# Adding up a sequence's attention state on VectorE instead of through an identity matmul

### Which function is being tuned?

```python
for t in range(S):
    ar, ai = (a_re_n[:, :, t, :, None], a_im_n[:, :, t, :, None])
    new_re = ar * S_re - ai * S_im
    new_im = ar * S_im + ai * S_re
    kv = np.einsum('bhd,bhe->bhde', k[:, :, t], v[:, :, t])
    S_re, S_im = (new_re + kv, new_im)
    y[:, :, t] = np.einsum('bhd,bhde->bhe', q[:, :, t], S_re)
...
h = x @ w_in
g = np.where(pos, h, np.where(neg, 0.0, (h + beta) ** 2 / (4.0 * beta)))
return (g @ w_out).astype(np.float32)
...
return (silu * val @ w_out).astype(np.float32)
```

### Which lines change?

The state of a sequence is no longer carried into the PSUM group by a matmul with the identity. Each chunk's own contribution is made alone in PSUM, and VectorE copies it (first chunk of a sequence) or adds it to the state in SBUF. The ScalarE copy is gone. The tables of SyncE, VectorE and ScalarE are laid out anew.

```diff
@@ -187,17 +187,17 @@
 
 
 SP_PLAN = {
-    0: [("store", 1), ("q", 2)],
-    2: [("v", 1)],
-    3: [("qT", 1), ("kT", 1)],
-    4: [("store", 2), ("q", -3)],
-    6: [("y", 0)],
+    0: [("store", 1), ("v", 1), ("q", 2)],
+    1: [("kT", 1)],
+    2: [("qT", 1)],
+    4: [("q", -3), ("y", 0)],
+    5: [("store", 2)],
+    6: [("k", -3)],
     7: [("v", 2), ("kT", 2)],
-    9: [("y", 1)],
-    10: [("qT", 2)],
-    11: [("k", -3), ("y", 2), ("store", -3), ("qT", -3)],
-    14: [("kT", -3), ("v", -3)],
-    15: [("q", -2)],
+    10: [("qT", 2), ("y", 1), ("y", 2)],
+    11: [("store", -3), ("qT", -3)],
+    14: [("kT", -3)],
+    15: [("v", -3), ("q", -2)],
 }
 
 
@@ -205,21 +205,21 @@
 
 DVE_PLAN = [
     ["lo", ("carry",), ("block", 1), "g"],
-    [("block", 2), "lo", ("qk", 1), ("block", 3), "g"],
-    [("mask", 0, 0), ("block", 4), "lo", ("mask", 0, 1), ("block", 5), ("block", 6), "g"],
+    [("block", 2), "lo", ("block", 3), ("qk", 1), ("block", 4), "g"],
+    [("mask", 0, 0), "lo", ("mask", 0, 1), ("block", 5), ("block", 6), "g"],
+    ["lo", ("block", 7), "g"],
+    ["lo", ("qk", 2), "g", ("state", 0), ("block", 8), ("block", 9)],
+    [("block", 10), ("block", 11), "lo", ("block", 12), ("block", 13), "g", ("block", 14), ("mask", 1, 0)],
+    ["lo", ("mask", 1, 1), "g", ("block", 15)],
+    ["lo", ("totals",), ("level", 0), "g", ("level", 1), ("level", 2), ("xlo", 0), ("power_in",)],
+    ["lo", ("state", 1), ("level", 3), ("level", 4), "g", ("apply", 0)],
     ["lo", "g"],
-    ["lo", ("block", 7), ("block", 8), ("qk", 2), "g", ("block", 9)],
-    [("block", 10), ("block", 11), "lo", ("block", 12), "g"],
-    ["lo", ("mask", 1, 0), ("block", 13), "g", ("mask", 1, 1), ("block", 14), ("block", 15), ("totals",)],
-    ["lo", ("level", 0), "g", ("level", 1), ("xlo", 0)],
-    ["lo", ("level", 2), ("level", 3), ("level", 4), "g", ("power_in",), ("apply", 0)],
-    ["lo", ("mask", 2, 0), "g"],
-    [("apply", 1), "lo", ("mask", 2, 1), "g"],
+    [("apply", 1), ("xlo", 1), "lo", ("mask", 2, 0), "g", ("mask", 2, 1)],
     [("apply", 2), "lo", "g"],
-    [("scale", 0), "lo", ("power",), "g", ("scale", 1)],
-    ["lo", ("scale", 2), ("xlo", 1), ("invert", 0), "g", ("invert", 1)],
-    [("kk",), "lo", "g", ("qk", 0)],
-    ["lo", ("xlo", 2), ("normalise",), "g"],
+    [("scale", 0), "lo", ("power",), "g"],
+    [("scale", 1), ("state", 2), "lo", ("scale", 2), ("invert", 0), "g"],
+    [("invert", 1), ("kk",), "lo", ("qk", 0), "g"],
+    [("xlo", 2), "lo", ("normalise",), "g"],
 ]
 
 ACT_PLAN = [
@@ -227,18 +227,18 @@
     ["hi", ("kt", 0), "up"],
     ["hi", "up"],
     ["hi", "up"],
-    [("y", 0), "hi", "up"],
-    [("state", 0), ("kt", 1), ("a_load",), "hi", "up"],
-    ["hi", ("xhi", 0), "up"],
+    ["hi", ("y", 0), "up"],
+    [("kt", 1), "hi", "up"],
+    [("a_load",), "hi", "up"],
+    ["hi", "up", ("xhi", 0), ("squares",)],
+    [("y", 1), "hi", "up"],
+    [("root",), "hi", ("kt", 2), "up"],
+    [("inverse",), "hi", ("xhi", 1), "up", ("pow01",)],
+    ["hi", "up", ("pow2",)],
     ["hi", "up"],
-    [("squares",), "hi", ("y", 1), "up", ("state", 1), ("kt", 2)],
-    [("root",), "hi", "up"],
-    [("xhi", 1), "hi", ("inverse",), "up"],
-    ["hi", "up", ("pow01",)],
-    ["hi", ("pow2",), "up"],
     [("y", 2), "hi", ("pow_inverse",), "up"],
-    ["hi", "up", ("state", 2), ("xhi", 2)],
     ["hi", "up"],
+    [("xhi", 2), "hi", "up"],
 ]
 
 
@@ -460,13 +460,6 @@
             for b in range(2):
                 act.dma_start(yd[n % 2][:, 4 * b:4 * b + 4, :], y64[64 * b:64 * b + D, :, :]).then_inc(y_stored, 16)
 
-        def act_state(act, n):
-            if n % SEQ_CH == SEQ_CH - 1:
-                return
-            act.wait_ge(st_done, kt_count(n) + 1)
-            act.wait_ge(y_done, n + 1)
-            nc.scalar.activation(state[:, :], turn[1][0:D2, 0:E], ACT.Copy).then_inc(s_copied, 1)
-
         def act_x_hi(act, n):
             h, c = n // NCH, n % NCH
             act.wait_ge(xf_loaded, 16 * (n + 1))
@@ -500,8 +493,8 @@
 
         def act_piece(act, piece, moe, att, scan, ahead):
             kind = piece[0]
-            if kind in ("y", "state", "xhi") and att is not None:
-                {"y": act_y, "state": act_state, "xhi": act_x_hi}[kind](act, chunk(att, piece[1]))
+            if kind in ("y", "xhi") and att is not None:
+                {"y": act_y, "xhi": act_x_hi}[kind](act, chunk(att, piece[1]))
             if kind == "kt" and att is not None:
                 act_kt(act, chunk(att, piece[1]))
             if kind == "nim" and scan is not None:
@@ -687,6 +680,18 @@
             nc.vector.tensor_tensor(at[:, 4 * half:4 * half + 4, :], turn[half][:, :].rearrange("p (g t) -> p g t", g=4),
                                     wide(mask[:, :], 1, 4), ALU.mult).then_inc(at_done, 1)
 
+        def dve_state(dve, n):
+            if n % SEQ_CH == SEQ_CH - 1:
+                return
+            dve.wait_ge(st_done, kt_count(n) + 1)
+            if n % SEQ_CH == 0:
+                wait(dve, y_done, n)
+                nc.vector.tensor_copy(state[:, :], turn[1][0:D2, 0:E]).then_inc(s_copied, 1)
+            else:
+                dve.wait_ge(y_done, n + 1)
+                wait(dve, s_copied, kt_count(n))
+                nc.vector.tensor_tensor(state[:, :], state[:, :], turn[1][0:D2, 0:E], ALU.add).then_inc(s_copied, 1)
+
         def dve_x_lo(dve, n):
             h, c = n // NCH, n % NCH
             dve.wait_ge(x_hi_done, n + 1)
@@ -706,7 +711,7 @@
 
         def dve_piece(dve, piece, att, scan, ahead):
             kind, rest = piece[0], piece[1:]
-            if kind in ("qk", "mask", "xlo"):
+            if kind in ("qk", "mask", "xlo", "state"):
                 half = scan if kind == "qk" and rest[0] == 0 else att
                 if half is None:
                     return
@@ -715,6 +720,8 @@
                     dve_qk(dve, n)
                 elif kind == "mask":
                     dve_mask(dve, n, rest[1])
+                elif kind == "state":
+                    dve_state(dve, n)
                 else:
                     dve_x_lo(dve, n)
             elif kind in ("power_in", "scale", "normalise"):
@@ -796,18 +803,13 @@
 
             if n % SEQ_CH == SEQ_CH - 1:
                 return
-            first = n % SEQ_CH == 0
             pe.wait_ge(kt_copied, 2 * kt_count(n) + 2)
             pe.wait_ge(at_done, 2 * n + 2)
             pe.wait_ge(v_loaded[n % 2], 16 * (n // 2 + 1))
-            if not first:
-                pe.wait_ge(s_copied, kt_count(n))
-                nc.tensor.matmul(turn[1][0:D2, 0:E], ident[0:D2, 0:D2], state[:, :], start=True, stop=False,
-                                 skip_group_check=True)
             for head in range(H):
                 last = nc.tensor.matmul(turn[1][0:D2, head * D:(head + 1) * D], ktok[:, head, :],
                                         v[:, n % 2, head * D:(head + 1) * D],
-                                        start=(first and head == 0), stop=(head == H - 1), skip_group_check=True)
+                                        start=True, stop=True)
             last.then_inc(st_done, 1)
 
         def pe_up(pe, s, i):
```

### Where does the old version spend its time?

One profiled execution on the slowest core, in us unless ns is written; L12 is line 12 of the kernel. 1 busy time (PEld: TensorE's weight loads), 2 busy tenths in 40 slices (PEclk: granted clock), 3 DMA queues, 4 the chain that ended last, 5 costly groups with the idle time before them and its releaser, 6 DMA issues. The chain is left out here.

```text
span 1224.7 us, 15025 instructions
## 1 busy us (share of the span) xinstructions
PE 1032.6 (84%) x5864; PEld 923.3 (75%) x5864; DVE 676.7 (55%) x1187; ACT 532.2 (43%) x842; POOL 28.7 (2%) x28
## 2 busy tenths in 40 slices
PE   0036598898997989979989992999999999999996
PEld 0035598787997879879989991788888888888885
DVE  4978779688697886877733452233332423224221
ACT  4515356465574663744644663332323323232221
POOL 0000000000000000000000001300000000000000
PEclk9997699899999999989989996899999999999999
DMA  4265351533414425234151424101001010000000
GB/s 154 77 185 169 116 154 59 161 112 104 162 59 147 150 74 177 60 116 135 51 164 53 123 66 135 39 1 52 1 1 52 0 51 0 26 1 1 26 1 28
DMA packets 76471, 99.23 MB, mean 81 GB/s; under 512 B 4722, under 2 KB 60018, under 8 KB 75378
## 3 DMA queue, kind: packets, MB, share of 16 engines
q1 hardware_dynamic: 69266, 81.80, 22.1%
q10 hardware_dynamic: 7136, 16.52, 3.9%
HBM read 65.28 MB, written 33.03 MB: 80 GB/s over the span
## 5 line engine op out<-in xcount | busy, mean ns | idle before, releaser
L1208 DVE TENSOR_TENSOR s_silu<-s_silu,s_val 128x512 f32<-128x512 f32 x72 | 49.4, 687 | 235.1 <-PE s_val L1248 227.2
L272 PE MATMUL f_up<-f_x_hi,f_wi_hi 128*128 128x384 f32 x384 | 132.8, 346 | 16.9 <-DVE f_x_lo L694 16.9
L281 PE MATMUL f_acc<-f_g_hi,f_wo_hi 128*128 128x384 f32 x384 | 141.1, 367 | 4.0 <-DVE f_g_lo L704 4.0
L272 PE MATMUL f_up<-f_x_lo,f_wi_hi 128*128 128x384 f32 x384 | 131.7, 343 | 0.0
L281 PE MATMUL f_acc<-f_g_lo,f_wo_hi 128*128 128x384 f32 x384 | 131.2, 342 | 0.0
L272 PE MATMUL f_up<-f_x_hi,f_wi_lo 128*128 128x384 f32 x384 | 131.2, 342 | 0.0
L281 PE MATMUL f_acc<-f_g_hi,f_wo_lo 128*128 128x384 f32 x384 | 131.2, 342 | 0.0
L756 PE MATMUL f_turn<-f_ident,f_kT 96*128 96x96 f32 x160 | 23.5, 304 | 115.1 <-DMA f_kT<-kd 109.2
L699 DVE SCALAR_TENSOR_TENSOR f_ramp<-f_ramp,f_up 128x384 f32<-128x384 f32 x128 | 70.3, 549 | 90.9 <-ACT f_ramp L485 90.7
L482 ACT ACTIVATE f_ramp<-f_up,f_consts 128x384 f32<-128x384 f32 x128 | 73.7, 576 | 102.5 <-PE f_up L272 99.9
L1191 ACT ACTIVATE s_g_hi<-s_silu 128x512 fp32r<-128x512 f32 x72 | 45.5, 632 | 156.7 <-DVE s_silu L1208 156.7
(11 more groups left out here) (122 smaller groups left out, 2185.1 us busy)
## 6 DMA issues: line engine op xcount, KB each, us to landing
qd<-f_qpk SPq DMA_DIRECT2D x24, 384.0 KB, 2.8
kd<-f_kpk SPq DMA_DIRECT2D x24, 384.0 KB, 3.6
f_qT<-qd SPq DMA_DIRECT2D x24, 384.0 KB, 3.7
f_kT<-kd SPq DMA_DIRECT2D x24, 384.0 KB, 4.5
f_big<-aP ACTq DMA_DIRECT2D x6, 1152.0 KB, 7.5
f_kk<-kP SPq DMA_DIRECT2D x8, 576.0 KB, 5.5
f_qraw<-qP SPq DMA_DIRECT2D x24, 192.0 KB, 4.6
f_v<-vP SPq DMA_DIRECT2D x24, 192.0 KB, 4.5
```

The lines of the kernel that those rows point to most:

```text
L272: last = nc.tensor.matmul(dst, w[:, i, k, :], xs[:, k, :], start=(k == 0 and w is wi[0] and xs is x[0]), stop=(k == KT - 1 and w is wi[1]))
L281: last = nc.tensor.matmul(acc[k][:, :], w[:, i, k * P:(k + 1) * P], g[:, t % LAG, :], start=(i == 0 and w is wo[0] and g is g_hi), stop=(i ...
L1208: nc.vector.tensor_tensor(silu[:, i % LAG, :], silu[:, i % LAG, :], ps_val[i % 2][:, :], ALU.mult)\
```

### How fast was the old version?

| what | us |
|---|---|
| median of 3 runs | 1223.97 |
| the profiled execution, its own time | 1226.3 |
| its span in the trace | 1224.7 |
| TensorE busy (matmuls) | 1032.6 |
| VectorE busy | 676.7 |
| ScalarE busy | 532.2 |
| identity matmuls on the state (L805), 32 instructions | 13.5 |
| ScalarE copies of the state (L468), 20 instructions, median of one | 0.487 |
| TensorE idle before the kT transposes (L756), whole span | 115.1 |
| TensorE idle before the qT/kT product (L772), whole span | 12.2 |
| TensorE idle before the up matmuls (L272), for x_lo | 16.9 |
| busy from 380 to 460 us: TensorE, VectorE, ScalarE | 71.29, 62.60, 46.79 |

### Faster or slower?

Change in run time: -1.6%.

| | us |
|---|---|
| before, median of 4 runs | 1223.97 (1222.09 to 1224.36) |
| with the change, median of 4 runs | 1203.88 (1203.72 to 1206.78) |
| ratio | 0.9844, 95% interval 0.9826 to 0.9862 |
| the profiled execution with the change, its own time and its span | 1206.78 and 1205.2 |

A forecast was written before the change was run, and what follows sets the result against it. TensorE was taken to set the pace in the first phase, with a kT wait once a step behind VectorE's chain. Gains of 6.8 + 6 - 2 = 11 us gave 1213 us, range 1202 to 1226.

The forecast's parts named there:

- The matmuls: Identity matmuls on TensorE, 0.65 us each, two a step: three of four count over seven steps, 6.8 us off.
- New waits for the state: Transposes of chunks 1 and 2 wait for the state, which VectorE delivers after g: 2 us taken off the gain.
- The shorter chain: VectorE's chain to TensorE's kT wait, once a step, gets 0.85 us shorter in each of seven steps: 6 us off.
- The slow matmuls after the wait: TensorE after the kT wait: 0.52 us for 0.34, clock at half; expected to remain, over 3 us of wait left.
- the sum of 11 us: Whole gain forecast: 6.8 us of matmuls plus 6 us of shorter chain, less 2 us of new waits.
- The way to slower: VectorE lags in slots 4 and 8, transpositions wait about 1.5 us twice a step: 1234 us; chance of slower 0.17.

### Why was the prediction right on the direction and wrong on the sources?

**The main cause.** The 20.1 us come from two things. With the new tables, the identity matmul kept and the state copied by VectorE, the kernel took 1209.21 us beside 1222.93 for the kernel before, 13.7 us less. The changed arithmetic on top of that took it to 1203.88 us, 5.3 us less; with the tables of before the same arithmetic made the kernel 7.6 us slower (1230.51 us). The 1.1 us that 13.7 and 5.3 lack to 20.1 are the difference of the two medians of the kernel before, 1223.97 and 1222.93. The largest single part that was measured is one entry of the SyncE table: with the qT load of chunk 2 put ahead of the xf load of chunk 1, and nothing else changed, the kernel before ran in 1213.4 us, 9.5 us faster.

**The matmuls: right in mechanism.** The prediction took 6.8 us off for identity matmuls of 0.65 us, with those of slot 12 swallowed by the wait that follows. Fourteen of 0.65 us left the seven steps, 9.1 us. Comparing the kernel with the new tables that keeps the identity matmul with the one that doesn't: slot 8 lost the full 4.6 us, slot 4 only 1.3 of 2.6 us. Slot 12 lost 1.95 us, and the idle time of slots 15 and 0 rose by 2.0 us. VectorE starts the q and k products of chunk 0 12.0 us after the up matmuls of slot 12 with or without that matmul (in one of six steps 13.1 us with it). So those three were swallowed, as said. In all the arithmetic is worth 5.3 us by the medians.

**New waits for the state: right in sum, by luck.** It took off 2 us for transposes that wait for VectorE. With the change those waits are 1.0 us in slot 4 (six of seven of them 0.13 us or less). Another 1.2 us are a wait that it did not name, in slot 9 for the copies of the transposed k, a ScalarE job that is late because two table loads and a square root stand ahead of it.

**The shorter chain: mis-sized, and not where it was looked for.** The prediction counted 0.85 us off TensorE's wait for kT in each of seven steps, 6 us. With the new tables and the identity matmul kept, the kT wait of the step boundary did not shrink: 31.9 us in slot 0 for 31.6 before. What fell is the idle time of slot 15, the waits for g_lo and x_lo, from 11.2 to 7.7 us, so that the two slots together lost 3.2 us. The products start 12.0 us after the up matmuls of slot 12, for 12.5 before in four of six steps, so the chain is 0.5 us shorter there and not 0.85. With the change VectorE has less to do on it but waits for ScalarE instead, from 150 to 740 us, before and with the change:

```profile
DVE f_big L657 <- ACT f_y_sb L442: 1.2, 1, 1.2
```

```profile
DVE f_big L650 <- ACT f_y_sb L442: 3.0, 4, 1.7
```

From the products on nothing changed: 5.2 to 5.7 us to the kT issue, 4 to 5 us until it lands. The slow matmuls after the wait stayed as well, as the prediction had it: the granted clock was at half (1.2 GHz) for 3.4 to 6.8 us around the boundary of each step from the second on, before and after.

**The step that failed: TensorE's other waits were left out.** The prediction took the kT wait at the boundary for the only one to be had. But the kernel before also waited 7.4 us for qT in slot 9, 2.9 us for kT of chunk 1 in slot 4 and 2.5 us for the masked products in slot 7, and the sum of 11 us has nothing for these. The first two are loads that stood in the SyncE queue behind another load's wait, and the change moved both ahead. Of the 12.8 us 1.0 are left in slot 4 and 1.2 in slot 9, now for other jobs, and slot 11 took 1.9 us back. The new tables with the moved copy were worth 13.7 us; 3.2 us of that is the boundary, and the other 10.5 us is the term that the sum lacks. Less the 2.8 us too many at the boundary, it makes most of the 9 us by which the forecast of 1213 us was too high. That 1203.88 us still lies in the range of 1202 to 1226 us is owed to the width of the range and not to the mechanism.

**The way to slower was real, in one of its two places.** The prediction named 1234 us for a VectorE that lags in slots 4 and 8. With the tables of before it came true in slot 4: 1230.51 us, with waits of up to 2.2 us for the state; slot 8 had no wait. Moving two scan blocks out of its way cut them from 7.9 to 0.2 us and the time to 1224.27 us. The new VectorE table does the same, and the waits for the state are as short there. The Trainium skill says in "TensorE: Matmul & The Clock Gate", section "Architectural detail: the array is 16× 32×32, not 1× 128×128", that VectorE's queue is strictly first in, first out. The trace agrees: in one step of the slower kernel the matmuls that make the state ended at 399.53 us, but VectorE started its copy at 401.81, as the next in line after g.

**What stays open.** Between the kernel before with the one entry (1213.4 us) and the kernel with all new tables and the identity matmul (1209.21 us) lie 4.2 us, 6.5 us in the seven steps of the two profiled executions. By slots they are in 4, 7 and 15 (3.1, 2.3 and 3.2 us less) against 1.8 us more in 11. The entry of kT of chunk 1 was not run by itself; that it took the waits of slot 4 away is read from the traces. The 2.5 us of slot 7 are gone in all six kernels in which VectorE takes the state over, the three with the old places of the masks among them, and 2.2 us of it are left in the kernel with only the qT entry moved, where ScalarE copies it; so that gain may belong to the lighter ScalarE and not to the tables. With the two entries swapped back in the changed kernel (xf ahead of qT again) it took 1207.74 us, only 3.9 us more, and 1.1 us of it in the seven steps. This fits a store of y that goes out earlier, 1.7 us after the y matmuls for 2.5, but the entry of ScalarE that makes it so was not undone by itself.

### What carries over to other kernels?

Where a queue issues loads in program order, list for each load when its buffer is free and when it goes out; here a gap of 5.4 us behind another load's wait was worth 9.5 us, more than the arithmetic of the change (5.3 us). An operation moved to another engine can cost more by its place in that engine's queue than by its length: 0.55 us of VectorE cost up to 2.2 us of TensorE at a time until the work ahead of it was moved. Work taken off an engine is a gain only where no wait follows: with the tables of before, where the kT load came late, TensorE's wait for it in slot 4 grew from 2.9 to 6.6 us when the 2.6 us of identity matmuls there were gone. And when a diff has both new arithmetic and a new layout, price every wait that the layout touches, not only the one that is largest.

### What did the runs show of the hardware?

- A wait was dearer than its idle time here. With the qT waits gone the interval of slot 9 fell by 8.7 us where 7.4 us of idle time were recorded, 0.26 us more for each of the five waits.
- The half clock is not bound to the wait of 4 to 5 us at the boundary. In the kernel with VectorE's state and the two scan blocks moved away it also stood for 3.4 us each from 261.6 and from 343.5 us, in slot 9, in the two steps where the product had waited 2.2 and 2.0 us for qT, and for 6.8 us from 558.5 us, in slot 4, where the transposes had waited 1.6 us for kT. Its slot 9 took 39.1 us, longer than the 37.1 of before with less idle time (6.5 for 7.4 us).
- The seven intervals with no attention matmul that changed and no idle time took 191.1 us before and after, so slots without waits repeat to a tenth of a microsecond; slots 0 and 1, with the half clock in them, do not.
